# Reordering a load queue: where the mask copies stand behind the operand parts, and the inverse sums are written and read back

## The diff under test

Masks get counts of their own (`masks_a_in`, `masks_b_in`), so that the counts of parts reach 96 a pair, not 128. In the queue of pair p the write of the inverse sums goes ahead of the parts of head a, the masks of head a follow right behind these, and then come the reading back of the sums, V, the next Q, and head b. GpSimd's split of the next pair waits for parts alone, VectorE's bits for masks alone, TensorE for both. The load of K waits for `k_low` instead of all copies.

```diff
             def load_k(p):
-                at_least(sp, asm_a, 128 * p)
-                at_least(sp, asm_b, 128 * p)
+                at_least(sp, k_low, p)
                 at_least(sp, pair_scaled, p - 2)
...
             def masks_a(p):
                 sp.wait_ge(bits_ready, 2 * (p + 1))
-                place(QB[0], SHARE, BITS, mask_rows(0, 0), asm_a)
+                place(QB[0], SHARE, BITS, mask_rows(0, 0), masks_a_in)
                 sp.wait_ge(keys_ready, 2 * (p + 1))
-                place(KB[0], SHARE, BITS, mask_rows(0, 1), asm_a)
+                place(KB[0], SHARE, BITS, mask_rows(0, 1), masks_a_in)
...
             for p in range(PAIRS):
+                if p >= 2:
+                    store_sums(p - 2)
                 parts_a(p)
+                masks_a(p)
                 if p >= 2:
-                    spread_sums(p - 2)
+                    load_sums(p - 2)
                 if p:
                     load_v(p)
                 if p + 1 < PAIRS:
                     load_q(p + 1)
-                masks_a(p)
-                all_b(p)
+                parts_b(p)
+                masks_b(p)
                 if p + 1 < PAIRS:
                     load_k(p + 1)
...
                 pool.tensor_scalar(QF[:, :], QF[:, :], SCALE, 1.0, ALU.mult, ALU.mult).then_inc(q_scaled, 1)
-                pool.wait_ge(asm_a, 128 * p)
-                pool.wait_ge(asm_b, 128 * p)
+                pool.wait_ge(asm_a, 96 * p)
+                pool.wait_ge(asm_b, 96 * p)
...
                 dve.wait_ge(bits_psum, m + 1)
-                at_least(dve, asm_a, 128 * (m // 2))
-                at_least(dve, asm_b, 128 * (m // 2))
+                at_least(dve, masks_a_in, 32 * (m // 2))
+                at_least(dve, masks_b_in, 32 * (m // 2))
...
                 if j == 0:
-                    pe.wait_ge(asm_b if n else asm_a, 128 * (h // 2 + 1))
+                    pe.wait_ge(asm_b if n else asm_a, 96 * (h // 2 + 1))
+                    pe.wait_ge(masks_b_in if n else masks_a_in, 32 * (h // 2 + 1))
```

More of the change, by code:

```diff
@@ L280, in build @@
         asm_b = sem("asm_b")
+        masks_a_in = sem("masks_a_in")
+        masks_b_in = sem("masks_b_in")
         s_ready = sem("s_ready")
@@ L452, in masks_a, with parts_b @@
                 sp.wait_ge(bits_ready, 2 * (p + 1))
-                place(QB[0], SHARE, BITS, mask_rows(0, 0), asm_a)
+                place(QB[0], SHARE, BITS, mask_rows(0, 0), masks_a_in)
                 sp.wait_ge(keys_ready, 2 * (p + 1))
-                place(KB[0], SHARE, BITS, mask_rows(0, 1), asm_a)
-            def all_b(p):
+                place(KB[0], SHARE, BITS, mask_rows(0, 1), masks_a_in)
+            def parts_b(p):
                 at_least(sp, s_ready, 2 * QT * p)
@@ L464, in all_b, with masks_b, store_sums, load_sums @@
                 place(KB[1], A, KHI, C, asm_b)
-                place(QB[1], SHARE, BITS, mask_rows(1, 0), asm_b)
-                place(KB[1], SHARE, BITS, mask_rows(1, 1), asm_b)
-            def spread_sums(p):
+            def masks_b(p):
+                place(QB[1], SHARE, BITS, mask_rows(1, 0), masks_b_in)
+                place(KB[1], SHARE, BITS, mask_rows(1, 1), masks_b_in)
+            def store_sums(p):
                 sp.wait_ge(sums_turned, p + 1)
                 sp.dma_start(sums[p], TURNED[0:2 * QT, :]).then_inc(sums_stored, 16)
+            def load_sums(p):
                 sp.wait_ge(sums_stored, 16 * (p + 1))
@@ L506, in _ @@
                     load_chunk(0, p // 2 + 1, w_in[:, 0:F], w_out, 0, 0)
-            spread_sums(PAIRS - 2)
-            sp.wait_ge(asm_a, 128 * PAIRS)
-            sp.wait_ge(asm_b, 128 * PAIRS)
+            store_sums(PAIRS - 2)
+            load_sums(PAIRS - 2)
+            sp.wait_ge(asm_a, 96 * PAIRS)
+            sp.wait_ge(asm_b, 96 * PAIRS)
             sp.wait_ge(s_ready, UNITS - QT)
```

## The computation

```python
def _attn_ref(q, k, v, proj):                 # q, k, v: (2, 8, 768, 64), proj: (64, 6)
    q_bits = (np.einsum('bhsd,dk->bhsk', q, proj) > 0)
    k_bits = (np.einsum('bhsd,dk->bhsk', k, proj) > 0)
    mask = bucket(q_bits)[..., :, None] == bucket(k_bits)[..., None, :]
    scores = np.where(mask, scale * q @ k.T, -1e9)
    attn = np.exp(scores - scores.max(-1, keepdims=True))
    return (attn / (attn.sum(-1, keepdims=True) + 1e-9)) @ v
...
x = rows(attn_out)                                          # (1536, 512)
h = x @ w_in; x = (h * sigmoid(1.702 * h)) @ w_out           # 512 -> 2048 -> 512
...                                                          # top 2 of 8 experts, each 512 -> 1024 -> 512
```

## The kernel as it stood

| | before |
|---|---|
| time, median of 3 | 967.56 us (966.53 to 969.69) |
| profiled execution, its span | 976.65 us, 974.9 us |
| PE busy | 904.9 us (93%) |
| POOL busy | 520.8 us (53%) |
| DVE busy | 411.0 us (42%) |
| ACT busy | 344.7 us (35%) |

### One profiled run, no edit

The page is one execution under the profiler, slowest core; times in us unless marked ns, Lnnn a source line. Parts: engine busy times, 40 slices in busy tenths (PEclk is TensorE's granted clock), DMA queues, the critical chain, the costliest instruction groups (busy, mean ns, idle before and its releaser), DMA issues.

```text
span 974.9 us, 14460 instructions
## 1 busy us (share of the span) xinstructions
PE 904.9 (93%) x4928; PEld 776.6 (80%) x4928; DVE 411.0 (42%) x687; ACT 344.7 (35%) x639; POOL 520.8 (53%) x259
## 2 busy tenths in 40 slices
PE   3998999979999999999999729999999999999995
PEld 2997989979988887778777628888888888888884
DVE  3897989969832232222222474222222222222221
ACT  1886878868821221112111302222222222222220
POOL 1658476673486000000019139897939398894654
PEclk8998999989999999999999859999999999999999
DMA  8555665535571010001031421472313145141593
GB/s 211 155 122 156 163 154 163 130 104 137 191 275 62 0 39 6 1 1 43 2 116 57 162 97 55 146 287 70 147 67 150 63 154 194 59 169 44 163 237 55
DMA packets 47624, 112.24 MB, mean 115 GB/s; under 512 B 6325, under 2 KB 6409, under 8 KB 47562
## 3 DMA queue, kind: packets, MB, share of 16 engines
q1 hardware_dynamic: 35338, 85.66, 28.7%
q0 software_dynamic: 6176, 14.43, 6.1%
q10 hardware_dynamic: 6048, 11.27, 3.1%
HBM read 68.69 MB, written 24.42 MB: 96 GB/s over the span
## 4 chain that ended last, share of the span: by engine, by line
PE 79%; DMA 5%; DVE 5%; SPq 4%; POOL 2%; ACT 2%; issue 1%; POOLq 0%; ACTq 0%; DVEq 0%
PE H L1496 6%; PE H L1498 6%; PE Y L1517 6%; PE H L1497 6%; PE Y L1519 6%; PE Y L1518 6%; PE HP L1346 5%; PE HP L1348 4%; PE HP L1347 4%; PE O L1269 4%; PE PT L1255 4%; PE YP L1366 4%; PE YP L1367 4%; PE YP L1368 4%; SPq L430 4%; DMA KB<-BITS 4%
## 5 line engine op out<-in xcount | busy, mean ns | idle before, releaser
L563 POOL TENSOR_TENSOR W<-RAW,NIL 128x2048 fp32r<-128x2048 f32 (+1 forms) x44 | 144.8, 3291 | 243.5 <-DMA RAW<-in_w_dram 243.4
L615 POOL TENSOR_TENSOR W<-RAW,W 128x2048 fp32r<-128x2048 f32 (+1 forms) x44 | 184.9, 4202 | 3.5
L985 DVE TENSOR_TENSOR HP<-HP,SG 128x512 f32<-128x512 f32 x48 | 33.6, 699 | 166.7 <-ACT SG L791 166.7
L900 DVE TENSOR_TENSOR PLO<-PT,PHI 128x512 fp32r<-128x512 f32 x144 | 98.2, 686 | 10.6 <-ACT PHI L749 8.2
L1496 PE MATMUL H<-W,TXH 128*128 x248 | 99.9, 403 | 1.8 <-DVE TXL L1173 1.8
L1517 PE MATMUL Y<-W,THH 128*128 x248 | 99.4, 401 | 2.0 <-DVE THL L1179 2.0
L749 ACT ACTIVATE PHI<-PT 128x512 fp32r<-128x512 f32 x144 | 85.9, 597 | 38.3 <-PE PT L1255 36.5
L895 DVE TENSOR_REDUCE NMX<-SP 128x1 f32<-128x768 f32 x96 | 90.4, 942 | 20.8 <-PE SP L1245 20.8
L858 ACT ACTIVATE THH<-TH 128x512 fp32r<-128x512 f32 x62 | 33.7, 596 | 180.0 <-DVE STG L1184 161.5
L1498 PE MATMUL H<-W,TXL 128*128 x248 | 97.2, 392 | 0.0
L1497 PE MATMUL H<-W,TXH 128*128 x248 | 97.2, 392 | 0.0
(11 more groups left out here) (218 smaller groups left out, 1827.9 us busy)
## 6 DMA issues: line engine op xcount, KB each, us to landing
RAW<-in_w_dram SPq DMA_DIRECT2D x32, 1024.0 KB, 9.6
result_slots<-ZERO SPq DMA_DIRECT2D x1, 7936.0 KB
result_slots<-STG ACTq DMA_DIRECT2D x31, 256.0 KB, 2.8
RAW<-in_w_in_dram SPq DMA_DIRECT2D x4, 1024.0 KB, 8.0
RAW<-in_w_out_dram SPq DMA_DIRECT2D x4, 1024.0 KB, 6.7
QF<-in_qt_dram SPq DMA_DIRECT2D x8, 384.0 KB, 5.4
KF<-in_kt_dram SPq DMA_DIRECT2D x8, 384.0 KB, 3.1
VF<-in_vt_dram SPq DMA_DIRECT2D x8, 384.0 KB, 5.0
```

The source lines that it names most:

```text
L563: pool.tensor_tensor(out, src, nil.to_broadcast(shape), ALU.add).then_inc(done, 1)
L615: pool.tensor_tensor(W[:, bass.ds(part + WPART + off, size)], RAW[slot * 2 + which][:, bass.ds(off, size)], W[:, bass.ds(part + off, size) ...
```

## A guess before measuring

The pair loop was taken as bound by TensorE, with gaps waiting for mask-bit copies. Gains of 11.7 us and perhaps 2 from the clock, against 3.5 back, partly returned by finer counts: net 10, 957.5 us, range 951 to 964.5.

## Timing with the edit

Slower: a run takes 0.77% more time than it did.

The changed kernel takes 974.93 us (median of 5, 974.30 to 979.86) where the kernel before takes 967.56 us (5 runs, 965.28 to 969.76): ratio 1.0077, interval 1.0047 to 1.0108. It is slower by 0.8%. A second set on another occasion, beside other runs of the kernel before, gave the same 1.0077 (1.0046 to 1.0107). The profiled execution took 979.86 us, its span is 978.0 us.

The account below looks back on a forecast made before the run.

Parts of the forecast that it names:

- The step that found the gain: Pair loop, TensorE's mask waits: mask copies right behind the operand parts land near 75.5, before TensorE asks at 77.0.
- the copy of 2.89 us: SyncE's queue: a mask copy with nothing ahead took 2.89 us, against 7.08 behind the sums, V and Q.
- The size of the gain: TensorE's mask waits: 10.2 us behind the first plus about 1.5 of the first, 11.7; perhaps 2 more from the clock.
- the low clock: Stretches after the two longest mask waits, clock granted at 0.8 instead of 0.9 to 1.0; perhaps 2 us more gain.
- the term against: Sums, V and Q go out some 3 us later, delaying GpSimd's splits; TensorE stalls in perhaps three pairs, 3.5 us back.
- 1.5 us of slack: Pair 3: GpSimd's splits end at 125.38, TensorE asks at 126.89; 3 us later it stalls by 1 to 1.5 us.
- The way to lose: Late sums hold GpSimd's splits back over 5 us in six pairs, TensorE stalls at mask bits: 975 us; slower 0.06.

## Afterwards

### Why the prediction was wrong

**The main cause.** The change put the reading back of the inverse sums, and with it V and Q, behind the mask copies of a pair's first head (head a), and these wait for the mask bits. GpSimd works in a fixed order: it scales X by the sums, splits V, scales Q, then splits the Q and K of the next pair, for which it also waits until the copies of the second head's parts (head b) are in. Both came late. The scaling of X went from 4.0 to 6.6 us ahead of the first scores of a pair to 0.3 to 2.0 us behind them, on average 5 to 6 us later. The copies of head b's parts, queued right behind all three loads, landed up to 9.6 us after their issue, and they were what GpSimd waited for last in nine of ten pairs of the two traces (1.3 to 3.9 us). Its split of the next K ended 16.3 to 18.9 us after the first scores. TensorE wanted it at 15.2 for the mask bits, which stand ahead of scores in its order, and a pair took 30.4 to 33.2 us where 28.1 was possible.

It is shown by one move: with nothing but the reading of the sums put back ahead of the masks, the kernel took 958.0 us, beside 976.63 us of the changed kernel on the same chip, and no wait for K is left. That move mends both delays: the sums come in time, and head b's last part in pair 4 lands 4.2 us after its issue. With V and Q alone put back it took 967.18 us: then the copies land in time, and the late sums leave GpSimd just on the edge (split done at 15.0 to 15.7 us, pairs of 29.1 to 29.8). So late sums alone used up the slack, and the late copies made the greater part of the wait: by an estimate from the rows, taking GpSimd's idle time before them out, its split in the changed kernel would have ended at 15.0 to 16.7 us. The load of K, which waits for the scaling of X as well, was not the limit: GpSimd's work on K began right behind that on Q in both traces of the changed kernel.

**The step that found the gain was right.** The prediction said that mask copies right behind the operand parts land before TensorE asks, and that the waits behind the first vanish. They did: 16.1 us of mask waits became 4.1, all of it at the start, where the wait shrank by 1.8 us (1.5 was forecast). One reading under it was wrong, without harm: the copy of 2.89 us that it took for one with nothing ahead is head b's last mask copy, which was issued behind head b's six part copies.

**The size of the gain was about right, from one trace.** The prediction took 10.2 us of waits behind the first, and 2 us for the low clock behind them, from an execution of 976.65 us, 9 us above the median of 967.56. A second trace of the same kernel, at 972.81 us, shows 7.2 us of waits. By an estimate from the rows the low clock was worth more than 2 us in both: behind the waits of pairs 2 and 6 the next bits began 17.2 to 18.2 us after the first scores instead of 15.2, 5.8 us for the two pairs in the first trace and 4.5 in the second (no other wait of TensorE there is longer than 0.8 us). The kernel with the reading of the sums alone put back has neither, and is 11.3 us faster than the kernel before beside it (958.0 against 969.3), where a net gain of 10 was forecast. That kernel has the early write of the sums and the finer counts too, so the close fit is in part luck.

**The step that failed is the term against.** The prediction saw that sums, V and Q would go out later and that GpSimd waits for the sums, gave this 3 us, set it against 1.5 us of slack, and booked 3.5 us in three pairs. Measured are some 15 to 20 us in five pairs. Three things were missing from the term.

- The delay against the scores was 5 to 6 us, not 3. The prediction moved the loads by the time the mask copies take to issue. But whatever stands behind these copies in a queue that issues in order also waits for the bits: the queue's waits for bits between 60 and 262 us went from 2.4 to 23.7 us. And the wait that the change took away had itself been slack: counted from the first scores of pair 1, the scaling of X in pair 2 began 2.9 us later (29.7 against 26.7), as booked, but the first scores of pair 2 came 4.7 us sooner (28.1 against 32.8).
- GpSimd's split waits for head b's parts too. Issued at the same point as before in an odd pair (1.3 us ahead of the first scores), they now had three loads just in front; the last took 6.8 and 9.4 us in pair 4 of two traces, and 4.2 us with the sums out of the way. The prediction had looked only at the masks' place behind the loads, not at who would be next behind them.
- Once TensorE starts the bits late, the way from them to the next scores grows too, from 12.4 to 13.6 us or more in each of five pairs. The waits listed there are for a result of VectorE that waits for ScalarE in turn (PLO behind PHI, 2.0 us in six waits); the kernel with V and Q alone put back has them too (2.4 us in eight waits). Why the way grows was not tested.

In sum, in five pairs the bits came late by 17.0 + 18.7 + 19.3 + 19.4 + 17.8 - 5 x 15.7 = 13.7 us (counted to the third of the bit products, undisturbed at 15.7), and the way to the scores grew by 6.4: some 20 us where 3.5 were booked (two stretches of 3.4 us at half clock lie in it); in the repeat of the changed kernel 8.9 and 6.3, some 15. Against this stand the mask waits with the low clock behind them (10.2 + 5.8 and 7.2 + 4.5 us in the two traces of the kernel before) and the later start of the kernel before. What is left over is 7.4 us by the medians. At the last scores the changed kernel is behind by 0.9 us in the first traces of the two kernels and by 2.4 in the second; crosswise it is 7.5 behind or 4.2 ahead, since executions differ. The traces thus show the loss in the loop, but less of it than the medians, and the account is not closed to the microsecond.

**The way to lose was named and priced too low.** The prediction's own sentence, late sums that hold GpSimd's splits back by over 5 us in six pairs so that TensorE stalls at the bits, at 975 us, is in substance what happened, at 974.93; in the traces it was five pairs, and late copies, which it did not name, set the end of the wait. That the number fits so closely is luck. All ways of getting slower together stood at 6%. The row with 1.5 us of slack should have spoken louder: it was the tightest number in the sum, and it held for every second pair; the others had 3.6 to 4.6 us (split done at 10.7 to 11.6 us, bits at 15.2), less than the delay too.

**The other parts of the change did good.** With the masks moved alone, without the early write of the sums and the finer counts, the kernel took 986.06 us, 1.0192 of the kernel before. The three loads put back ahead of the masks, with those parts kept, gave 963.95 us. Which of the two parts does it was not tried. Whether V and Q are better ahead of the masks or behind is not settled: 0.994 (0.9911 to 0.9969) ahead and 0.9899 (0.9857 to 0.9941) behind, as shares of the kernel before, and unchanged code showed 1.0038 against itself.

On transfers the Trainium skill has, in DMA: Bandwidth & Descriptors, "Two DMAs through the same engine are not ordered", that descriptors of one queue of one DMA engine start in order but are pipelined. The traces agree as far as they show it: a copy of 192 KB issued behind the loads lands 2.6 us later (6.8 against 4.2) than with the sums out of the way, and in pair 3 of the changed kernel a part copy issued 0.8 us behind the load of Q landed 1.1 us before it (109.1 against 110.1). The same page, in "Issuing engines are not separate DMA queues", says that another issuing engine saves only issue time; no run here tried one.

### What to carry to other kernels

Before moving a transfer in a queue that issues in order, list what falls behind it, and which wait it inherits: a copy that waits for a computed value makes all that follow wait for it too. Loads that a busy in-order engine needs early go into the queue's idle time ahead of such a wait. A gain on the chain is only as large as the slack of the next loop allows, so compare what is pushed back with the tightest gap (here 1.5 us in every second pair) and multiply by the number of rounds; a wait that is taken away may have been the slack of others; and take the size of a wait from more than one trace where the profiled execution is not at the median.

### What the runs showed of the hardware

In a wait of 3.6 us in the kernel before, which ended at 80.65 us, the granted clock fell to half (1.2 of 2.4 GHz) at 79.3 and stayed there for 6.8 us, into the work after it. The stretches behind the wait (us; sums of the engines' busy time; clock; DMA share; GB/s):

```profile
80.70:83.70 3.00, 3.00 (x12) 3.00 (x13) 1.36 (x2) 0.00 (x0) 1.79 (x2) 0.50 0.65 149
83.70:86.70 3.00, 3.00 (x16) 3.00 (x16) 1.79 (x3) 1.48 (x4) 2.02 (x2) 0.60 0.27 74
86.70:89.70 3.00, 2.77 (x22) 2.47 (x20) 2.34 (x6) 2.53 (x6) 2.92 (x3) 1.00 1.00 379
```

TensorE shows 100% busy in the first two, with 12 and 16 products where the third has 22: a busy share hides this. Shorter waits stand ahead of such a fall too, but not every one: in the first trace of the changed kernel two waits of 2.0 us, which ended at 122.7 and 155.9, were followed by 3.4 us at half clock; a wait of 3.0 us, which ended at 189.3, was not. The kernel with the sums ahead of the masks, without such waits, kept the full clock from 36 us past the end of attention:

```profile
36.00:290.00 254.00, 251.91 (x1735) 233.99 (x1734) 208.67 (x342) 190.94 (x393) 171.78 (x115) 1.00 0.60 164
```
